# Recurrent attention and two gated layers on one core: order of the copies, of the loads, and of the signals at the end

## What was changed

The two pairs of heads of each group are ordered 0, 3 and 1, 2 instead of 0, 1 and 2, 3, so that the packed pair is in group 0, and it is copied first; `pack` waits for all even copies and the first two odd ones, while `split_hi` now waits for the rest itself. The loads of the next step, issued in one go at a step's start before, are issued one by one at the places of the step before it. At the very start the key load of group 1 and the first mask go from ScalarE's queue to SyncE's, ahead of the decays, and VectorE makes the copies of the even keys of step 0. Level 32 loads 32 keys as weights instead of 64. The last `project` signals after each of its three banks.

```diff
-        def y_places(s, x):
-            return ((X, (0, 1)),) if x == 0 else ((X, (0,)), (Y3, (1,)))
+        def y_places(x):
+            return ((Y3, (1,)), (X, (0,))) if x == 0 else ((X, (0, 1)),)
...
             def pack(s):
                 sp.wait_ge(s_yeven, 3 * (s + 1))
-                sp.wait_ge(s_yodd, 6 * (s + 1))
+                sp.wait_ge(s_yodd, 6 * s + 2)
...
-            for x in range(2):
-                at = place_of(0, x)
-                sp.dma_start(cols(slice(0, P), at, S), rkw_d[0, x, :, 0:S]).then_inc(s_rk[x], 16)
+            load_r(0, 0)
+            load_r(0, 1)
+            load_k(0, 1)
+            sp.dma_start(first_mask[:], first_d).then_inc(s_first, 16)
             for x in range(2):
                 load_w(0, x)
...
-            for x in range(2):
-                load_v(0, x)
-            for x in range(2):
-                load_rk(1, x)
-                load_w(1, x)
-            for n in range(6):
-                place_begins(0, n + 2)
-                load_slice(n)
-            for s in range(1, NSTEP + 1):
-                pack(s - 1)
-                for x in range(2):
+            for s in range(NSTEP + 1):
+                if s:
+                    pack(s - 1)
+                if s == NSTEP:
+                    break
+                for i in range(1, NPLACE):
+                    place_begins(s, i)
                     if s + 1 < NSTEP:
-                        sp.wait_ge(s_slot[x], NSLOT * s)
-                        load_rk(s + 1, x)
-                        load_w(s + 1, x)
-                for x in range(2):
-                    if s < NSTEP:
-                        load_v(s, x)
-                for n in range(6, NF1) if s == 1 else ():
-                    place_begins(s, n // 2 - 1)
-                    load_slice(n)
+                        if i == 1:
+                            load_r(s + 1, 0)
+                        elif i == 3:
+                            load_k(s + 1, 0)
+                        elif i == 4:
+                            load_r(s + 1, 1)
+                        elif i == 5:
+                            load_k(s + 1, 1)
+                        elif i == 6:
+                            load_w(s + 1, 0)
+                        elif i == 7:
+                            load_w(s + 1, 1)
+                    if i == 2:
+                        for x in range(2):
+                            load_v(s, x)
+                    for n in range(i - 2, i - 1) if s == 0 and i > 1 else range(2 * i + 2, 2 * i + 4) if s == 1 and 2 <= i <= 6 else ():
+                        load_slice(n)
...
                 if s:
-                    pe.wait_ge(s_yeven, 3 * (s - 1) + 1 + 2 * x)
-                    pe.wait_ge(s_yodd, 6 * (s - 1) + 2 + 4 * x)
+                    pe.wait_ge(s_yeven, 3 * (s - 1) + 2 + x)
+                    pe.wait_ge(s_yodd, 6 * (s - 1) + 4 + 2 * x)
...
-                            last = nc.tensor.matmul(att_ps[x][half(g), h, c * n:(c + 1) * n],
-                                                    cols(head(h), S + at, C), queries, start=True, stop=True)
+                            keys = HALF if slot == TOP else C
+                            last = nc.tensor.matmul(att_ps[x][g * C:g * C + keys, h, c * n:(c + 1) * n],
+                                                    cols(head(h), S + at, keys), queries, start=True, stop=True)
...
-                last.then_inc(s_o, 1)
+                    if n == NALL - 1:
+                        last.then_inc(s_last, 1)
+                if n < NALL - 1:
+                    last.then_inc(s_o, 1)
...
             for x in range(2):
                 nc.vector.memset(A[x][:], 0.0).then_inc(s_clear, 1)
+
+            for x in range(2):
+                dve.wait_ge(s_rk[x], 32)
+                nc.vector.tensor_copy(AP(rkwd, decay_at(x), [[WID, P], [2, S // 2]]),
+                                      AP(rkwd, place_of(0, x) + S, [[WID, P], [2, S // 2]])).then_inc(s_bonus[x], 1)
...
-                    act.wait_ge(s_pack, 32 * -(-(at + w) // SEG))
+                    steps = -(-(at + w) // SEG)
+                    act.wait_ge(s_pack, 32 * steps)
+                    act.wait_ge(s_yeven, 3 * steps)
+                    act.wait_ge(s_yodd, 6 * steps)
...
-                act.wait_ge(s_o, first_of(t + 1))
+                if t < NB1 + NB2 - 1:
+                    act.wait_ge(s_o, first_of(t + 1))
                 for k in range(KT):
+                    if t == NB1 + NB2 - 1:
+                        act.wait_ge(s_last, k + 1)
```

More of the change, by code:

```diff
@@ L144, in build @@
         s_out = sem("out_stored")
+        s_last = sem("last_sum_done")
         def block_of(n):
@@ L231, in y_out @@
                 return Y3[rows, :].rearrange("p (c g t) -> p g c t", g=2, t=C)[:, g]
-            out = X[rows, 2 * x:2 * x + 2 - x, s * SEG:(s + 1) * SEG].rearrange("p a (c g t) -> p g a c t", g=2, t=C)[:, g]
-            return out if x == 0 else out[:, 0]
+            out = X[rows, x:2 * x + 1, s * SEG:(s + 1) * SEG].rearrange("p a (c g t) -> p g a c t", g=2, t=C)[:, g]
+            return out if x else out[:, 0]
         def y_in(x, rows, g, pairs):
@@ L243, in _, with load_r, load_k @@
         def _(sp):
-            def load_rk(s, x):
+            def load_r(s, x):
                 at, i = place_of(s, x), (2 * s + x) % 4
                 sp.dma_start(cols(slice(0, P), at, S), rkw_d[s, x, :, 0:S]).then_inc(s_rk[i], 16)
-                sp.dma_start(cols(slice(0, P), at + S, S), rkw_d[s, x, :, S:2 * S]).then_inc(s_rk[i], 16)
+            def load_k(s, x):
+                at, i = place_of(s, x) + S, (2 * s + x) % 4
+                sp.dma_start(cols(slice(0, P), at, S), rkw_d[s, x, :, S:2 * S]).then_inc(s_rk[i], 16)
             def load_w(s, x):
@@ L568, in take_odd_y @@
                 dve.wait_ge(s_slot[x], NSLOT * (s + 1))
-                for to, pairs in y_places(s, x):
+                for to, pairs in y_places(x):
                     if to is Y3 and s:
@@ L572, in take_odd_y @@
                     for h in range(2):
-                        nc.vector.tensor_copy(y_out(to, s, x, half(h), 1), y_in(x, half(1 - h), 1, pairs)).then_inc(s_yodd, 1)
+                        nc.vector.tensor_copy(y_out(to, s, x, head(h), 1), y_in(x, head(1 - h), 1, pairs)).then_inc(s_yodd, 1)
             def split_lo(t):
@@ L650, in bonus @@
                     nc.scalar.activation(dst, src, ACT.Copy, scale=u_sb[:, j:j + 1]).then_inc(s_bonus[x], 1)
-                nc.scalar.activation(AP(rkwd, k_at, [[WID, P], [2, S // 2]]), AP(rkwd, r_at + S, [[WID, P], [2, S // 2]]),
-                                     ACT.Copy).then_inc(s_bonus[x], 1)
+                if s:
+                    nc.scalar.activation(AP(rkwd, k_at, [[WID, P], [2, S // 2]]), AP(rkwd, r_at + S, [[WID, P], [2, S // 2]]),
+                                         ACT.Copy).then_inc(s_bonus[x], 1)
             def take_high(s, x):
@@ L736, in _ @@
             act.dma_start(u_sb[:], u_d).then_inc(s_u, 16)
[L737 to L740, removed]
+            act.dma_start(cols(slice(0, P), place_of(0, 0) + S, S), rkw_d[0, 0, :, S:2 * S]).then_inc(s_rk[0], 16)
             act.wait_ge(s_zero, 1)
@@ L809, in turned @@
         return out.reshape(B, NPAIR, P, S)
-    rkw = np.stack([turned(r), turned(k), turned(w)], 3).reshape(B, 2, 2, P, 3, 2, SEG)
+    order = [0, 3, 1, 2]
+    rkw = np.stack([turned(r), turned(k), turned(w)], 3)[:, order].reshape(B, 2, 2, P, 3, 2, SEG)
     rkw = np.ascontiguousarray(rkw.transpose(0, 5, 1, 3, 4, 2, 6).reshape(NSTEP, 2, P, 3 * S))
@@ L814 @@
     vv[..., :D] = v.reshape(B, NPAIR, 2, NT, P, D).transpose(0, 1, 4, 3, 2, 5)
-    vv = vv.reshape(B, 2, 2, P, 2, NT // 2, P).transpose(0, 4, 1, 3, 2, 5, 6).reshape(NSTEP, 2, P, S)
+    vv = vv[:, order].reshape(B, 2, 2, P, 2, NT // 2, P).transpose(0, 4, 1, 3, 2, 5, 6).reshape(NSTEP, 2, P, S)
     uu = np.zeros((2, HP, NPAIR), f4)
     uu[:, :D] = u.reshape(NPAIR, 2, D).transpose(1, 2, 0)
-    uu = uu.reshape(P, NPAIR)
+    uu = np.ascontiguousarray(uu.reshape(P, NPAIR)[:, order])
     s, i = np.arange(P)[:, None] % C, np.arange(HALF)[None, :]
```

## The program it belongs to

```python
for t in range(S):
    cur = einsum('bhd,bhe->bhde', u * k[t], v[t])
    y[t] = einsum('bhd,bhde->bhe', r[t], state + cur)
    state = w[t][..., None] * state + einsum('bhd,bhe->bhde', k[t], v[t])
x = y as (B*S, H*D)
h = x @ w_in;  g = h * clip(h + 3, 0, 6) / 6;  x = g @ w_out          # 384 -> 2048 -> 384
out = ((x @ w_a) * (x @ w_b)) @ w_out2                                # 384 -> 1536 -> 384
```

## Where the time went without the edit

| | before |
|---|---|
| median of 3 runs | 1033.52 us (1032.93 to 1033.63) |
| profiled execution, its span | 1032.26 us, 1030.2 us |
| TensorE matmul busy | 990.4 us (96%) |
| VectorE busy | 462.8 us (45%) |
| ScalarE busy | 361.5 us (35%) |
| GpSimd busy | 115.2 us (11%) |
| HBM traffic over the span | 42 GB/s |
| mean granted TensorE clock | 0.991 |

### Profiler output for the unedited kernel

The page is one execution under the profiler, slowest core; times in us unless marked ns, Lnnn a source line. Parts: engine busy times, 40 slices in busy tenths (PEclk is TensorE's granted clock), DMA queues, the critical chain, the costliest instruction groups (busy, mean ns, idle before and its releaser), DMA issues.

```text
span 1030.2 us, 24501 instructions
## 1 busy us (share of the span) xinstructions
PE 990.4 (96%) x10904; PEld 853.9 (83%) x10904; DVE 462.8 (45%) x793; ACT 361.5 (35%) x660; POOL 115.2 (11%) x129
## 2 busy tenths in 40 slices
PE   5599889999999999999999999999999999999997
PEld 4598879897888888888999988888888888888886
DVE  6587877868586854343435323222222222222221
ACT  1445544352525344333435422212222222221222
POOL 2244330202020202000003420000000000000000
PEclk9889999999999999999999999999999999999999
DMA  6463121303030101000003300000000000000000
GB/s 215 160 195 93 72 72 62 131 3 131 3 130 3 39 6 49 1 1 0 1 1 118 113 1 1 31 1 1 31 1 0 32 0 1 31 1 1 31 1 31
DMA packets 17543, 46.16 MB, mean 45 GB/s; under 512 B 2336, under 2 KB 3360, under 8 KB 17440
## 3 DMA queue, kind: packets, MB, share of 16 engines
q1 hardware_dynamic: 16864, 43.79, 12.5%
q10 hardware_dynamic: 576, 0.82, 0.2%
HBM read 38.70 MB, written 4.72 MB: 42 GB/s over the span
## 4 chain that ended last, share of the span: by engine, by line
PE 87%; DVE 7%; issue 2%; ACT 2%; DMA 1%; ACTq 0%; SPq 0%; DVEq 0%
PE h_ps L460 47%; PE acc_ps L476 31%; PE att_ps L380 6%; DVE rkwd L563 2%; DVE rkwd L546 1%; PE att_ps L390 1%; DVE A L520 1%; DVE X L573 1%; ACT rkwd L650 1%; DVE G L595 1%; PE att_ps L414 1%; PE att_ps L430 1%; PE att_ps L366 0%; DMA rkwd<-rkw_in 0%; PE att_ps L402 0%
## 5 line engine op out<-in xcount | busy, mean ns | idle before, releaser
L460 PE MATMUL h_ps<-XH,W_rest 128*128 128x512 f32 x720 | 231.4, 389 | 0.0
L476 PE MATMUL acc_ps<-G,W 128*128 128x384 f32 (+1 forms) x1008 | 218.4, 361 | 0.0
L460 PE MATMUL h_ps<-XH,W 128*128 128x384 f32 (+1 forms) x672 | 213.5, 372 | 4.7 <-DVE X_lo L579 4.7
L595 DVE TENSOR_TENSOR G<-act,G 128x512 fp32r<-128x512 f32 (+1 forms) x184 | 129.5, 704 | 168.4 <-ACT G L727 168.1
L476 PEld LDWEIGHTS acc_ps<-G,W 128*128 128x128 f32 x1008 | 182.2, 189 | 17.2
L727 ACT ACTIVATE G<-act 128x512 fp32r<-128x512 f32 (+1 forms) x184 | 109.3, 594 | 194.2 <-PE acc_ps L476 94.9
L590 DVE TENSOR_TENSOR act<-act,h_ps 128x512 f32<-128x512 f32 x72 | 49.5, 688 | 282.1 <-ACT act L716 282.1
L460 PEld LDWEIGHTS h_ps<-XH,W_rest 128*128 128x128 f32 x720 | 135.1, 188 | 28.1
L460 PEld LDWEIGHTS h_ps<-XH,W 128*128 128x128 f32 x672 | 126.2, 190 | 18.5 <-issue 4.8
L716 ACT ACTIVATE act<-h_ps 128x512 f32<-128x512 f32 x72 | 43.1, 598 | 278.0 <-PE h_ps L460 278.0
L460 PE MATMUL h_ps<-X_lo,W_rest 128*128 128x512 f32 x360 | 140.0, 389 | 0.0
(11 more groups left out here) (50 smaller groups left out, 649.2 us busy)
## 6 DMA issues: line engine op xcount, KB each, us to landing
rkwd<-rkw_in SPq DMA_DIRECT2D x46, 384.0 KB, 5.5
rkwd<-v_in SPq DMA_DIRECT2D x16, 384.0 KB, 5.7
W_raw<-w_in SPq DMA_DIRECT2D x16, 384.0 KB, 3.7
W_rest_raw<-w_in SPq DMA_DIRECT2D x10, 576.0 KB, 3.7
out<-X SPq DMA_DIRECT2D x18, 256.0 KB, 2.2
X<-Y SPq DMA_DIRECT2D x16, 72.0 KB, 2.6
W_first_raw<-w_in SPq DMA_DIRECT2D x2, 576.0 KB, 4.3
rkwd<-rkw_in ACTq DMA_DIRECT2D x2, 384.0 KB, 5.5
```

What stands on the lines that cost most here:

```text
L460: last = nc.tensor.matmul(h_ps[i][:, 0:w], weights(second, f, wp, half * DM + k * P), X_lo[:, k, STARTS[t]:STARTS[t] + w] if xp else XH[:, ...
L476: last = nc.tensor.matmul(acc_ps[:, k, 0:w], weights(second, f, wp, at + k * P), G[buffer(n)][:, gp, 0:w], start=(f == 0 and p == 0), stop ...
L595: nc.vector.tensor_tensor(g[:, 1, 0:w], act_sb[buffer(n)][:, 0:w], g[:, 0, 0:w].bitcast(fp32), ALU.subtract).then_inc(s_glo, 1)
```

## A guess before measuring

TensorE, busy 96% of the span, was taken as the bound, so only its gaps, the two ends or its own instructions could matter. 0.5 + 1.2 + 1.1 + 1 - 0.5 = 3.3 us, giving 1030.2 us, between 1027.2 and 1032.3.

## On the chip

Faster: a run takes 0.62% less time than it did.

The kernel takes 1027.2 us (1026.2 to 1028.28), where before it took 1033.58 us in the same comparison: ratio 0.9938, interval 0.9919 to 0.9957. A second comparison, with more runs, gave 1026.71 us beside 1033.29 us, 0.9930 (0.9917 to 0.9944). So about 6.4 us are gone where 3.3 were forecast.

What follows compares the result with a forecast made beforehand.

Steps and rivals of the forecast that it cites:

- the shorter weights: Level 32, 96 matmuls a step: halved loaded weights save up to 4 us if loading limits, nothing if issue does; counted 1 us.
- the turn from step 0 to step 1: Packing transfer waits for fewer copies, goes out 1.1 to 1.2 us earlier, and the first block's split moves with it: 1.2 us.
- The end: Third reading of the sums starts 1.1 us behind the last matmul; a signal for each third lets it start at once: 1.1 us.
- The cost of four odd copies instead of two: First pair waits for four odd copies before its bank is free, some 0.3 us; 0.5 us added to the time over the steps.
- The start: Before TensorE's first matmul: idle VectorE copies the even keys instead of ScalarE, so about 0.5 us leave the path.
- The spread loads: Next step's loads issued one by one over the places of the step before: counted as nothing.
- The way to slower: Next step's decays, loaded last in places 6 and 7, arrive a microsecond late in seven steps: 1037 us; chance of slower 0.04.

## Review

### Why the gain was twice the forecast

The forecast was 3.3 us, to 1030.2 us, with 1027.2 us as the lower end of its range; measured were 6.4 us, to 1027.2 us, and in a second comparison 6.6 us. The direction was right and the sum half of what came. Three terms failed: the shorter weights were worth about 2 us and not 1, the new order of the outputs shortened the steps' starts by 0.6 us and did not cost 0.5, and the turn from step 0 to step 1 gave nothing that repeats and not 1.2. About 2 us of the gain stay unexplained. The largest part that the runs show is the shorter weights of level 32: with them alone the kernel took 1031.39 us beside 1033.51 us, and the whole change with 64 keys put back took 0.9958 of the time before instead of 0.9930 to 0.9938.

**The end, 1.1 us forecast: right.** The sums are read and stored bank by bank behind the last three matmuls of each. From the last group of matmuls to the end of the span it was 6.58 us (1023.62 to 1030.2) and is 5.41 (1020.99 to 1026.4): 1.17 us. It repeats: behind the last place of step 7 every trace with the new signals is 1.2 to 1.3 us shorter than every trace without.

**The shorter weights of level 32, 1 us forecast: the term that was mis-sized.** The prediction named both cases, up to 4 us if loading limits the group and nothing if the issue of pairs does, and counted 1 us without a row that decided between them. A kernel with other widths in five levels settled the case: 96 pairs take 1.60 us with 64 weight columns, 1.09 with 32, 1.04 with 16, and half the moving columns make no difference. Loading does limit, and 0.5 us a step are saved. Not all of it arrives: in steps 1, 2 and 4 TensorE waits one tile later for something that does not come sooner (in step 2 late instructions are the likely reading, in the others it is not shown), and that wait grew by 0.55, 0.50 and 0.36 us. What is left is about 2 us in the time, with an interval from nothing to 3.2 us; between step 3 and step 7, which repeat, it is 1.4 us with the shorter weights alone and 1.5 us in the whole change.

**The cost of four odd copies instead of two, 0.5 us against the change: the sign was wrong.** The prediction let the first pair of heads wait longer for its bank at the steps' starts. The wait for these copies did not grow (3.9 us in all before and after, split otherwise). What the prediction had not seen is that the later release of the first group also starts GpSimd later, so that VectorE's rest of G (what rounding leaves over of a gated tile) no longer finds GpSimd at work: 0.56 us instead of 0.89, at the starts of three steps where TensorE is released through VectorE. With the new order alone, the stretch from step 3 to step 7 was 0.6 us shorter; as a time it is 0.5 us within an interval that holds zero.

**The start, 0.5 us forecast: about 0.4.** The copy of the even keys left ScalarE's path. In the two profiled executions TensorE starts at 7.47 instead of 7.70 us, only 0.23 sooner, because ScalarE began 0.19 us later (6.25 instead of 6.06); over all traces TensorE starts at 7.25 to 7.52 us in the seven with the new start and at 7.70 to 7.85 in the three with the old, 0.4 us apart in the mean.

**The turn from step 0 to 1, 1.2 us forecast: nothing that repeats.** The prediction let the packing transfer go out sooner and moved the split of the first block with it. The packing transfer went out 1.0 us sooner behind the first copy (1.79 instead of 2.77 us), as forecast. But the split began 3.55 instead of 3.24 us behind it, and its VectorE part took 2.60 instead of 1.95 us: it now starts 0.03 us behind the first of GpSimd's products (46.86 and 46.83 us), where it started 1.04 us behind it (48.44 and 47.40). So the first tile comes 8.64 us behind that copy where it came 8.66; over all traces it is 8.34 to 9.48 us in the eight with the new order, 8.66 and 8.77 in the two with the old. The step that failed was to move the end of a chain by what its first link gains.

**The spread loads, counted as nothing: open.** With all loads in one go the kernel took 0.9955 of the time before and, in a second comparison, 0.9942, against 0.9938 and 0.9930 with the loads spread; with those of step 0 alone, or of the later steps alone, in one go it took 0.9934 and 0.9931. From step 3 on the traces agree within 0.5 us. So 0 to 2 us, if anything, and nearly all of it in the first three steps. The one sign of it is TensorE's wait called issue in step 0: 2.25 us in the mean of six traces with the loads of that step in one go, 1.40 in four with them spread, with ranges that overlap.

**The way to slower**, that the decays of the next step arrive late, did not happen: no wait for them stands among TensorE's waits.

Together these parts make about 4.3 us: 2.1 for the weights, 1.2 for the end, 0.6 for the order and 0.4 for the start. That they come within about 1 us of the forecast is luck: the weights and the order gave 2.2 us more than was counted, the turn 1.2 us less. The remaining 2 us are not explained. They lie in the first three steps, where the kernel after differs by 2.9 us between its own two traces (182.08 and 179.21 us to the last place of step 3), with the place at which the granted clock falls to its lower level and with TensorE's waits called issue. Whether the start, the loads or both together make these fall better was not separated; the start alone was not run.

### What to carry to other kernels

With small matmuls, ask of the weights first: columns that are loaded and never read cost as much as used ones, until a floor is met (here 1.04 us for 96 pairs of load and matmul, at 32 and at 16 columns). Then look one step on, at what the engine waits for next: time saved just ahead of a wait whose end does not move comes back as a longer wait. And where two parts' medians are to be told apart by 1 us, cut the trace at matmuls that both kernels have and compare the stretches that repeat, since the rest may scatter by more than the question.

### What the runs showed that was not expected

- A product of GpSimd and a two-input instruction of VectorE that overlap delay the one that came second: 0.89 instead of 0.56 us on VectorE, or 1.21 instead of 0.83 us on GpSimd; a lead of 0.03 us is enough.
- Groups of 96 pairs of load and matmul do not go below 1.04 us, whether 16 or 32 weight columns are loaded and 16 or 32 columns move.
- TensorE waits at the turning of the keys of step 2 in every trace, at 129 us before and after, 1.9 to 2.3 us behind the end of an instruction transfer, and this wait takes what was saved in front of it (1.51 and 2.01 us).
